# Experts: the rows between the two products go through a DRAM scratch by halves, and VectorE turns them in 32x32 blocks

### What does this kernel compute?

```python
def _moe_ref(x, modality_id, w_gate, modality_bias, w1, w2):
    # w1: 8 x 512 x 1024, w2: 8 x 1024 x 512, all float32
    logits = x @ w_gate + modality_bias[modality_id]
    e_idx = np.argmax(logits, axis=1)
    ...
    for e in range(E):
        mask = e_idx == e
        h = np.maximum(x[mask] @ w1[e], 0.0)
        out[mask] = gate_w[mask, None] * (h @ w2[e])
    return out
def _moe2_ref(x, w1, w2, w3, w_out):
    h = np.maximum(np.maximum(x @ w1, x @ w2), x @ w3)
    return h @ w_out
```

### What does the change do?

h goes, each half of 512 columns by itself, from SBUF to a scratch in DRAM and back. The store writes it in an order in which a partition reads back a quadrant of the rows, so that VectorE's turning of 32 x 32 blocks (into PSUM) gives blocks of the turned h; VectorE then copies and subtracts them into `hT` by a strided view. TensorE no longer turns h. Rows of w2 are reordered on the host to fit. `relu` goes by halves and stands ahead of `x_out`; the product by w2 waits for the halves of hT one after the other, and `h_out` waits for the product before; `hidden` waits for both halves of the last `relu`. At the last tile `yT_out(0)` now stands ahead of `h_out`. The numbers table is longer by 25 entries in the same DMA, and its lanes are in another order.

```diff
+    second = arrays["moe_w2"]
+    arrays["moe_w2"] = np.ascontiguousarray(second.reshape(EXPERTS, 2, QUADRANTS, QUADRANTS, HIDDEN, MODEL).transpose(
+        0, 1, 3, 2, 4, 5)).reshape(second.shape)
...
+    lanes_turned = np.arange(P).reshape(QUADRANTS, P // QUADRANTS).T.reshape(P)
+    all_numbers = np.concatenate([lanes_turned, np.arange(SLOT_TILES)]).astype(np.float16)
+    numbers_dram = nc.inline_tensor(np.broadcast_to(all_numbers[None, :, None], (P, P + SLOT_TILES, T)).copy(), name="numbers").ap()
+    hidden_dram = nc.dram_tensor("hidden_by_quadrant", [2, P * BANK], F32).ap()
...
         x_turned, x_near, x_T_done = sem("x_rows_turned"), sem("x_rows_near"), sem("x_rows_T_done")
-        h_filled, h_done = sem("h_filled"), sem("h_done")
-        h_turned, h_near, hT_done = sem("h_turned"), sem("h_near"), sem("hT_done")
+        h_begun, h_filled, h_done = sem("h_first_half_filled"), sem("h_filled"), sem("h_halves_done")
+        h_sent, h_back = [sem(f"h_sent{s}") for s in range(2)], [sem(f"h_back{s}") for s in range(2)]
...
+            def hidden_there_and_back(t):
+                halves = [h[:, s * BANK:(s + 1) * BANK] for s in range(2)]
+                for s in range(2):
+                    sp.wait_ge(h_done, 2 * t + (s + 1))
+                    sp.dma_start(hidden_dram[s].rearrange("(a p e) -> p a e", a=QUADRANTS, p=P),
+                                 halves[s].rearrange("p (a e) -> p a e", a=QUADRANTS)).then_inc(h_sent[s], 16)
+                for s in range(2):
+                    sp.wait_ge(h_sent[s], 16 * t + 16)
+                    sp.dma_start(halves[s], hidden_dram[s].rearrange("(p x) -> p x", p=P)).then_inc(h_back[s], 16)
+            hidden_there_and_back(0)
             with sp.Fori(0, PAIRS_OF_TILES) as it:
                 for r in range(2):
+                    hidden_there_and_back(2 * it + (r + 1))
                     store(2 * it + r, r)
...
+                if t:
+                    pe.wait_ge(h_done, 2 * t)
...
-                last.then_inc(h_filled, 1)
-
-            def turn_hidden(t):
-                pe.wait_ge(h_done, t + 1)
-                for f in range(KF):
-                    last = nc.tensor.transpose(hT_ps[:, f // 4, f % 4 * P:(f % 4 + 1) * P], h[:, f * P:(f + 1) * P], ident[:])
-                last.then_inc(h_turned, 1)
-
-            def result(t, final_tile=False):
+                    last.then_inc((h_begun, h_filled)[side], 1)
+            def result(t):
                 ready, parity = table("needed", t, HALF_LOADS, E * HALF_LOADS), table("parity", t, 0, 1)
 
                 pe.wait_ge(w2_done, ready)
-                pe.wait_ge(hT_done, t + 1)
+                pe.wait_ge(hT_done, 2 * t + 1)
                 if t:
...
-                    if f == KF // 2 and final_tile:
-                        pe.wait_ge(hT_done, SLOT_TILES + 1)
+                    if f == KF // 2:
+                        pe.wait_ge(hT_done, 2 * t + 2)
...
-            turn_hidden(0)
...
-                turn_hidden(t)
             turn_y(0, range(JT))
-            result(SLOT_TILES - 1, True)
+            result(SLOT_TILES - 1)
...
+            def halves_before(it, k, s):
+                return 4 * it + (2 * k + s)
             def relu(it, k):
-                dve.wait_ge(h_filled, 2 * it + k + 1)
-                nc.vector.tensor_scalar(h[:].rearrange("p (a f) -> p a f", a=2), h_ps, 0.0, None,
-                                        ALU.max).then_inc(h_done, 1)
+                for s in range(2):
+                    dve.wait_ge((h_begun, h_filled)[s], 2 * it + k + 1)
+                    if not (isinstance(it, int) and 2 * it + k == 0):
+                        dve.wait_ge(h_turned, halves_before(it, k, s) - 1)
+                    nc.vector.tensor_scalar(h[:, s * BANK:(s + 1) * BANK], h_ps[:, s, :], 0.0, None, ALU.max).then_inc(h_done, 1)
 
             def h_out(it, k):
-                near, rest = (hT[:, part, :].rearrange("p (a f) -> p a f", a=2) for part in range(2))
-                dve.wait_ge(h_turned, 2 * it + k + 1)
-                nc.vector.tensor_copy(near, hT_ps).then_inc(h_near, 1)
-                dve.wait_ge(h_near, 2 * it + k + 1)
-                nc.vector.tensor_tensor(rest, hT_ps, near.bitcast(F32), ALU.subtract).then_inc(hT_done, 1)
+                for s in range(2):
+                    near, rest = (hT[:, part, s * BANK:(s + 1) * BANK].rearrange("p (c g i) -> p c g i", c=QUADRANTS, g=QUADRANTS)
+                                  for part in range(2))
+                    by_block = hT_ps[:, s, :].rearrange("p (g c i) -> p c g i", c=QUADRANTS, g=QUADRANTS)
+                    before = halves_before(it, k, s)
+                    dve.wait_ge(h_back[s], 32 * it + (16 * k + 16))
+                    if not (isinstance(it, int) and 2 * it + k == 0):
+                        dve.wait_ge(hT_done, before - 1)
+                    nc.vector.transpose(hT_ps[:, s, :], h[:, s * BANK:(s + 1) * BANK]).then_inc(h_turned, 1)
+                    dve.wait_ge(h_turned, before + 1)
+                    if not (isinstance(it, int) and 2 * it + k == 0):
+                        dve.wait_ge(tiles_done, 2 * it + k)
+                    nc.vector.tensor_copy(near, by_block).then_inc(h_near, 1)
+                    dve.wait_ge(h_near, before + 1)
+                    nc.vector.tensor_tensor(rest, by_block, near.bitcast(F32), ALU.subtract).then_inc(hT_done, 1)
...
             with dve.Fori(1, first_step) as it:
                 for k in (1, 2):
+                    relu(it, k)
                     x_out(it, k + 1)
-                    relu(it, k)
                     y_out(it, k - 1)
...
             it = PAIRS_OF_TILES - 1
+            relu(it, 1)
             x_out(it, 2)
-            for k in (1, 2):
-                relu(it, k)
-                y_out(it, k - 1)
-                if k == 1:
-                    h_out(it, k)
-            dve.wait_ge(h_turned, SLOT_TILES)
-            for half_of_h in range(2):
-                near, rest = (hT[:, part, half_of_h * BANK:(half_of_h + 1) * BANK] for part in range(2))
-                nc.vector.tensor_copy(near, hT_ps[:, half_of_h, :]).then_inc(h_near, 1)
-                dve.wait_ge(h_near, SLOT_TILES + half_of_h)
-                nc.vector.tensor_tensor(rest, hT_ps[:, half_of_h, :], near.bitcast(F32), ALU.subtract).then_inc(hT_done, 1)
+            y_out(it, 0)
+            h_out(it, 1)
+            relu(it, 2)
+            y_out(it, 1)
             yT_out(0)
+            h_out(it, 2)
             y_out(it, 2)
...
```

More of the change, by code:

```diff
@@ L1104, in build_moe @@
     below, powers, total, total_eps = softmax
-    numbers_dram = nc.inline_tensor(np.broadcast_to(np.arange(P, dtype=np.float16)[None, :, None], (P, P, T)).copy(), name="numbers").ap()
+    lanes_turned = np.arange(P).reshape(QUADRANTS, P // QUADRANTS).T.reshape(P)
+    all_numbers = np.concatenate([lanes_turned, np.arange(SLOT_TILES)]).astype(np.float16)
+    numbers_dram = nc.inline_tensor(np.broadcast_to(all_numbers[None, :, None], (P, P + SLOT_TILES, T)).copy(), name="numbers").ap()
+    hidden_dram = nc.dram_tensor("hidden_by_quadrant", [2, P * BANK], F32).ap()
     with ExitStack() as ctx:
@@ L1116, in build_moe @@
         in_lane = over("in_lane", [P, P, T], F16)
-        numbers = over("numbers", [P, P, T], F16)
+        numbers = over("numbers", [P, P + SLOT_TILES, T], F16)
+        lane_numbers, tile_numbers = numbers[:, 0:P, :], numbers[:, P:, :]
+        assert over.end[0] <= SMALL_TABLES + base
         over.end[0] = SMALL_TABLES + base
@@ L1188, in build_moe @@
         x_turned, x_near, x_T_done = sem("x_rows_turned"), sem("x_rows_near"), sem("x_rows_T_done")
-        h_filled, h_done = sem("h_filled"), sem("h_done")
-        h_turned, h_near, hT_done = sem("h_turned"), sem("h_near"), sem("hT_done")
+        h_begun, h_filled, h_done = sem("h_first_half_filled"), sem("h_filled"), sem("h_halves_done")
+        h_sent, h_back = [sem(f"h_sent{s}") for s in range(2)], [sem(f"h_back{s}") for s in range(2)]
+        h_turned, h_near, hT_done = sem("h_halves_turned"), sem("h_halves_near"), sem("hT_halves_done")
         tiles_done, y_done = sem("tiles_done"), sem("y_done")
@@ L1659, in lanes @@
                 tiles = slice(first, first + n)
-                return nc.vector.tensor_tensor(in_lane[:, :, tiles], numbers[:, :, tiles],
+                return nc.vector.tensor_tensor(in_lane[:, :, tiles], lane_numbers[:, :, tiles],
                                                lane16[:, tiles].unsqueeze(1).broadcast_to([P, P, n]), ALU.is_equal)
@@ L1664, in vector_part @@
             dve.wait_ge(halved, 3)
-            nc.vector.tensor_tensor(in_tile[:], numbers[:, 0:SLOT_TILES, :], tile16[:].unsqueeze(1).broadcast_to([P, SLOT_TILES, T]),
+            nc.vector.tensor_tensor(in_tile[:], tile_numbers, tile16[:].unsqueeze(1).broadcast_to([P, SLOT_TILES, T]),
                                     ALU.is_equal).then_inc(routed, 1)
@@ L1833, in vector_part @@
             h_out(0, 0)
```

(4 more changed lines are left out.)

### Where does the old version spend its time?

How to read it: one execution, slowest core, us unless ns; L and a number is a source line. 1 busy time by engine, 2 the same in 40 slices (tenths; PEclk the granted TensorE clock), 3 DMA queues, 4 the chain that set the end, 5 groups by cost and what they waited for, 6 DMA issues and landing times.

```text
span 954.3 us, 25052 instructions
## 1 busy us (share of the span) xinstructions
PE 902.6 (95%) x9803; PEld 775.3 (81%) x9803; DVE 536.2 (56%) x1008; ACT 341.5 (36%) x750; POOL 329.9 (35%) x346
## 2 busy tenths in 40 slices
PE   6978899999997889999999999999999999999998
PEld 3457677777876668888888888889999999999997
DVE  7986879999994854444444764443524232333231
ACT  6975667777775424320001340343110101111100
POOL 0237564334322478750001780785420202010100
PEclk9987999999999899999999999999999999999999
DMA  4789667787765876550001571564110202000001
GB/s 144 273 239 284 179 186 208 205 223 199 203 139 184 275 251 205 176 169 17 23 23 38 175 211 41 155 186 146 45 56 1 67 1 67 1 34 1 34 1 34
DMA packets 71611, 121.59 MB, mean 127 GB/s; under 512 B 26648, under 2 KB 30888, under 8 KB 69496
## 3 DMA queue, kind: packets, MB, share of 16 engines
q1 hardware_dynamic: 47336, 74.50, 27.1%
q10 hardware_dynamic: 18784, 30.56, 10.8%
q0 software_dynamic: 5424, 15.58, 5.1%
HBM read 93.71 MB, written 26.90 MB: 126 GB/s over the span
## 4 chain that ended last, share of the span: by engine, by line
PE 76%; DVE 11%; issue 6%; POOL 2%; ACT 2%; DMA 2%; DVEq 1%; ACTq 0%; SPq 0%; POOLq 0%
PE moe_banks L1560 24%; PE moe_banks L1481 13%; PE moe_banks L1515 13%; PE moe_banks L1577 8%; DVE hid L153 5%; PE o_ps L675 4%; PE s_ps L637 3%; DVE probs L772 3%; DVE pT L784 2%; PE s_ps L687 2%; PE moe_banks L1499 2%; PE s_ps L654 2%; POOL slots L1289 2%; PE s_ps L629 1%; PE moe_banks L1463 1%
## 5 line engine op out<-in xcount | busy, mean ns | idle before, releaser
L1289 POOL TENSOR_TENSOR slots<-x_tok,slots 128x512 fp32r<-128x512 f32 (+1 forms) x116 | 140.8, 1251 | 154.0 <-ACT slots L1380 153.8
L1560 PE MATMUL moe_banks<-yT,slots 128*128 128x384 f32 x1080 | 193.1, 334 | 0.0
L1560 PEld LDWEIGHTS moe_banks<-yT,slots 128*128 128x128 f32 x1080 | 188.0, 188 | 0.5
L1380 ACT CAST slots<-x_tok 128x512 fp32r<-128x512 f32 (+1 forms) x116 | 67.6, 602 | 249.6 <-PE moe_banks L1481 126.2
L1481 PE MATMUL moe_banks<-slots,xT 128*128 x600 | 144.9, 397 | 0.8 <-issue 0.8
L1515 PE MATMUL moe_banks<-slots,hT 128*128 x600 | 140.4, 390 | 2.1 <-issue 1.5
L1515 PEld LDWEIGHTS moe_banks<-slots,hT 128*128 128x128 f32 x600 | 112.5, 188 | 26.1 <-issue 2.8
L1481 PEld LDWEIGHTS moe_banks<-slots,xT 128*128 128x128 f32 x600 | 112.0, 190 | 24.4 <-issue 1.5
L826 ACT ACTIVATE probs<-probs,negmax 128x576 f32<-128x576 f32 x144 | 110.9, 770 | 40.5 <-DVE negmax L772 39.4
L772 DVE CUSTOM_DVE_ANT_0 probs<-s_ps,bias 128x576 f32<-128x576 f32 x144 | 104.5, 752 | 28.8 <-PE s_ps L637 13.6
L675 PE MATMUL o_ps<-pT,v_raw 32*64 32x160 f32 (+1 forms) x4608 | 100.2, 301 | 5.6 <-issue 3.4
(11 more groups left out here) (179 smaller groups left out, 1086.0 us busy)
## 6 DMA issues: line engine op xcount, KB each, us to landing
x_tok<-in_moe_w ACTq DMA_DIRECT2D x96, 256.0 KB
v_raw<-in_v SPq DMA_DIRECT2D x64, 288.0 KB, 5.5
bias_table<-staged SPq DMA_DIRECT2D x36, 296.0 KB, 3.1
bias<-bias_table SPq DMA_DIRECT2D x32, 288.0 KB, 6.1
result_rows<-y SPq DMA_DIRECT2D x25, 256.0 KB, 2.0
q_raw<-in_q SPq DMA_DIRECT2D x16, 320.0 KB, 4.1
k_raw<-in_k SPq DMA_DIRECT2D x16, 288.0 KB, 3.2
x_tok<-in_moe_w ACTq DMA_DIRECT2D x24, 192.0 KB
```

The costliest lines, as they stand in the source:

```text
L1289: nc.gpsimd.tensor_tensor(rest, raw(n, rows), near.bitcast(F32), ALU.subtract).then_inc(part_done(e, part)[0], 1)
L1380: nc.scalar.copy(near, raw(n, rows)).then_inc(near_done, 1)
L1560: last = nc.tensor.matmul(u_ps[m], final_weight(far, slots, m, d, a, f), yT[:, c, d, :], start=(d == 0 and k == 0), stop=(d == KD - 1 and ...
```

### How fast was the old version?

| what | value |
|---|---|
| median of 3 runs | 953.8 us (953.51 to 958.79) |
| span of the profiled execution | 954.3 us, granted clock 0.980 |
| busy PE / DVE / ACT / POOL | 902.6 / 536.2 / 341.5 / 329.9 us |
| busy in the tile stage, 340 to 400 us | PE 58.50 of 60 us, DVE 29.84, ACT 20.56, POOL 47.47; DMA share 0.68, 211 GB/s |
| the same, 460 to 520 us | PE 60.00 of 60 us, DVE 27.24, ACT 0.19, POOL 0; DMA share 0.06, 23 GB/s |
| bias table's store (296 KB) and load (288 KB), issue to landing | 3.1 and 6.1 us |
| copy of y out of PSUM, and each of the operations of `x_out` (128 x 512) | 0.69 us |

### Faster or slower?

Run time went up by 1.0%.

| | before | after |
|---|---|---|
| median | 953.65 us | 964.07 us |
| ratio to before | | 1.0102, 95% interval 1.0062 to 1.0141 |
| span of the profiled execution, granted clock | 954.3 us, 0.980 | 959.7 us, 0.974 |
| first product by w1 to the start of the last layer | 328.23 to 644.99: 316.76 us | 328.13 to 650.47: 322.34 us |
| the last layer to the end of the span | 309.31 us | 309.23 us |

A forecast was written before the change was run, and what follows sets the result against it. The prediction took TensorE to bound the kernel in the tile stage: 953.8 - 20.9 (transposes gone) + 4.4 (last tile) + 2 (first tile), about 939.5 us. It predicted 940 us, 933 to 953 in 8 of 10 cases.

The forecast's parts named there:

- 20.9 us off for the tiles: Tile stage: taking eight transposes of h off TensorE saves 0.87 us a tile, 20.9 us over 24 tiles.
- the two ends: First and last tile of the stage: 2 us and 4.4 us were added to the time for them.
- TensorE bounds the stage, and a tile falls from 12.24 to 11.37 us: Tile stage: TensorE is busy all 12.24 us of a tile; without 0.87 us of transposes it takes 11.37 us.
- So the middle tiles should not wait: Middle tiles: hT's halves and the DRAM trip are ready before TensorE wants them, so no time is lost.
- 5 to 7 us for the way of a half through DRAM: Each tile: 256 KB out and back, weights loading beside it, estimated from a store of y landing in 2.0 us.
- The 9 us: Middle tiles: about 9 us are left for the way through DRAM, from the end of the product that fills h.
- the way to the other side that the prediction named: While weights load, trip nears 9.2 us, relu slips, 12 tiles wait 3 us each: about 975 us; slower by over 1%: 0.12.
- The first tile, 2 us lost: First tile: the round trip stands behind VectorE's weight work; 2 us were given for it.
- The last tile, 4.4 us lost: Last tile: y's copy, six yT operations and three on the first half delay the product's start by 4.4 us.

### Why was the prediction wrong?

The prediction took 20.9 us off for the tiles, added 6.4 us for the two ends and came to 940 us; the kernel takes 964.07 us. The main cause is that TensorE waits for h to come back from DRAM in the first tiles and in a few later ones, where weights load beside the trip and tiles already run late. With the trip left out and all else of the change kept, the kernel takes 944.25 us, 0.9917 of the time before; with it, 1.0102. With the traffic kept and only the wait for it gone, it takes 946.57 us. Tiles are counted here from one start of the product by w2 to the next, with products 0 to 24.

- **TensorE bounds the stage, and a tile falls from 12.24 to 11.37 us: right where TensorE doesn't wait.** The twelve tiles from product 4 to 16 take 11.34 to 11.46 us each and gained 10.4 us together.
- **"So the middle tiles should not wait": this step failed.** From product 0 to 23 the profiled pair gained 4.2 us (282.94 to 278.74), where 0.87 us a tile would give 20. The prediction took 5 to 7 us for the way of a half through DRAM, from one store's 2.0 us, and had 9 us to spend, counted from the end of the product that fills h to the moment its first half is wanted. On quiet tiles, beside which no weights load, that is right: the store lands in 2.3 us and the load in 2.7 us. In the first tiles, while weights load, the medians are 3.9 and 4.5 us, and from the store's issue to VectorE's turning 12.9 us passed at the first tile and 8.7 us at the fourth. Loading only a quarter of the weights' columns brought the four tiles behind the first result product from 56.97 to 47.47 us with the trip still waited for. The Trainium skill, page "DMA: Bandwidth & Descriptors", section "Issuing engines are not separate DMA queues", says that DMAs of SyncE, ScalarE and GpSimd run on the same 16 DMA engines and interleave. The trace agrees: SyncE's trip grew from 2.3 + 2.7 to 3.9 + 4.5 us while ScalarE's loads ran, on another queue.
- **The 9 us were not there either.** They suppose that relu, which moves h out of PSUM, follows that product at once. Once one tile is late, VectorE finishes its hT late, the next relu comes late, and so does the next store: at the fourth tile the store went out at 382.95 us, 2.5 us behind the start of the product that should hide it (380.46), where a quiet tile's goes out with it (464.20 and 464.19). So a late tile delays the next. Where the tile before was on time, loads alone cost nothing: from 412 to 424 us, with a DMA share of 0.87, the tiles took 11.37 and 11.36 us. And with a quarter of the loads, where TensorE stood still for 5.05 us before the first product, the tile behind it took 13.37 us and the next ones 11.37 us. That the lateness and the loads are needed together is read from these rows; no run changed the lateness alone. This is the way to the other side that the prediction named, relu slipping behind late work on hT, which it priced at 975 us with twelve tiles waiting 3 us each. Its place was right and it got too small a chance; eight tiles, not twelve, took longer than the 12.24 us of a usual tile before (12.56 to 16.18 us).
- **The first tile, 2 us lost: near the number, but by luck.** It lost 2.3 us against the profiled execution of the kernel before, in which VectorE itself waited 3.65 us ahead of the first hT. In an execution with the same tiles' work and only the longer table and the scratch added, the first result product comes 15.72 us into the stage, not 19.80, and against that the loss is 6.3 us. Without the trip it comes at 14.31 us, with it at 22.06. TensorE stood still for 8.65 us before that product; the round trip of the first tile is the term that was mis-sized. Most of the early loss stands in the next four tiles: 56.97 us where 45.5 were forecast, 11.5 us, of which 4.3 us are left without the trip (49.82 us). The four tiles from product 16 to 20 lost another 3.1 us of their gain in the same way (50.40 us, 47.32 without the trip).
- **The last tile, 4.4 us lost: too small.** From product 23 to the last layer it lost 7.5 us: 5.2 us before the last product starts, and 2.3 us in the product, which the sum left out. It ran at a lower granted clock (0.68) behind the pause and took 8.07 us in place of 5.61. The yT operations stand ahead of the last turning as forecast, and without the trip that stretch is as long (22.02 us, 21.54 with it); with the order turned round 3.1 us of that stretch came back, not all, since the half itself then comes 2.58 us late.
- **The clock.** The granted clock was 0.74 to 0.76 over the slow products of the first tiles, that is partly 1.2 GHz in place of 2.4, each time after TensorE had waited (8.65, 2.72 and 1.89 us). Not every such wait did it: in the kernel with the last order turned round the fourth product came after 2.13 us and took 5.72 us. With matmuls of no use put into the waits the clock over these products was 1.00 and they took 5.6 to 5.75 us, but the four early tiles became only 1.5 us shorter and the kernel took 962.15 us. The lower clock follows from the wait and adds a little; it isn't the main cause.

By stage the account of the profiled pair is: products 4 to 16 gave 10.4 us; products 16 to 23 gave 1.6 us in place of the 6.1 us that 0.87 us a tile would give; the first tiles took 10.1 us and the last 7.5 us. Together that is 5.6 us slower. The medians differ by 10.4 us. The longer numbers table and the DRAM scratch alone, put into the kernel before, change nothing (ratio 0.9999). But in that run's profiled execution the old tiles' stage is 313.73 us in place of 316.76, and against it the changed kernel's stage (322.34 us) is 8.6 us longer, most of the 10.4 us. The rest lies within what single executions differ by ahead of the stage, which starts between 326.8 and 333.6 us in the profiled executions of these kernels. One profiled execution each doesn't tell how the 10.4 us are shared out; that stays open.

### What carries over to other kernels?

Price a trip through DRAM in the stretch in which it runs, beside the loads that run there, and not by the landing time of a lone store: here 256 KB there and back took about 5 us where no weights loaded, and about 8 to 13 us in the first tiles, where they did. Compare it with the slack that is left there when the tile before is already late, and not with that of a steady tile. Work taken off the bounding engine is worth its time only where what replaces it is done before the engine asks for it; the first and last tiles, which have nothing to hide behind, need a reckoning of their own.

### What did the runs show of the hardware?

Traffic that nobody waits for was nearly free: with the trip's traffic running unwaited, the DMA share was 0.99 over 60 us (319 GB/s) and the stage was as short (303.34 us) as with no trip at all (303.50 us), though the median load of weights took 4.9 us to land over those 60 us, in place of 3.1 us. The granted clock of the slow products was 0.74 over the first (350.2 to 357.6 us) and 0.76 over the fourth (394.1 to 401.2 us), and with matmuls put into the wait before them it was 1.00 over each of the same products. VectorE's turning of 128 x 512 float32 from SBUF into PSUM took 0.72 us, and its copy out of PSUM in 32-column pieces 0.69 us, as long as a plain copy.
